# Attention's batch loop written out on all engines, and MoE's h turned once in fp32 instead of twice in two parts

## The diff under test

Attention's batch loop is written out in full on every engine (VectorE, ScalarE, TensorE through one function that lists the steps; GpSimd's loop over the splits of q and k and the loop of the loads likewise), with the same steps in the same order. In MoE, ScalarE writes relu(h) as one fp32 tile; TensorE turns that tile once, with the fp32 identity; ScalarE reads the turned tile into the high part, and VectorE then subtracts that from the turned tile to make the low part.

```diff
             return moved(by_dve, m + HT) - moved(by_dve, HT)
         return sum(dve_takes[x % QT] == by_dve for x in range(m))
 
-    def each_step(engine, step):
-
-        for n in range(TAIL):
-            step(0, n)
-        with engine.Fori(0, B - 1) as b:
-            for n in range(TAIL, HT):
-                step(b, n)
-            for n in range(TAIL):
-                step(b + 1, n)
-                step(b, HT + n)
-        for n in range(TAIL, HT + TAIL):
-            step(B - 1, n)
+    def each_step(step):
+
+        for n in range(B * HT + TAIL):
+            b, at = divmod(n, HT)
+            if b < B:
+                step(b, at)
+            if b and at < TAIL:
+                step(b - 1, HT + at)
 
     x_dram = nc.dram_tensor("x_rows", [N, DM], F32, kind="Internal").ap()
     y_dram = nc.dram_tensor("y_rows", [N + P, DM], F32, kind="Internal").ap()
...
         xs = place("xs", [P, DM], at=ZA)
         xsT_hi = place("xsT_hi", [P, CH, P], F32R)
         xsT_lo = place("xsT_lo", [P, CH, P], F32R)
-        h_hi = place("h_hi", [P, F], F32R)
-        h_lo = place("h_lo", [P, F], F32R)
+        h32 = place("h32", [P, F])
         hT_hi = place("hT_hi", [P, FC, P], F32R)
         hT_lo = place("hT_lo", [P, FC, P], F32R)
         ys = place("ys", [P, DM])
...
 
                 sp.wait_ge(qk_split, 3 * (h - SLOT))
                 load_qk(0, h)
-            with sp.Fori(0, B - 1) as b:
+            for b in range(B - 1):
                 for c in range(PAIRS):
 
                     sp.wait_ge(heads_done, b * H + (2 * c + 2 + AHEAD))
...
 
                 g = r * SLOT + slot
                 pool.wait_ge(qk_loaded[slot], r * (LOADS_QK * 16) + LOADS_QK * 16)
-                if not isinstance(r, int):
+                if r:
 
                     pool.wait_ge(scores_ready, r * (SLOT * QT) + (slot + 1 - SLOT) * QT)
                     pool.sem_inc(waited_pool, 1)
...
                 pool.tensor_tensor(lo[:, :, P:SEG], sinks_k, hi[:, :, P:SEG].bitcast(F32), ALU.subtract)\
                     .then_inc(qk_split, 1)
 
-            for slot in range(1, SLOT):
-                split_qk(0, slot)
-            with pool.Fori(1, B * H // SLOT) as r:
-                for slot in range(SLOT):
-                    split_qk(r, slot)
+            for h in range(1, B * H):
+                split_qk(*divmod(h, SLOT))
 
             def split_win(q):
                 pool.wait_ge(win_staged[q], 16)
...
                 pe.wait_ge(xsT_split, t + 1 + PRIMED)
                 for hf in range(2):
                     pe.wait_ge(w1_split, r * 2 + hf + 1)
-                    pe.wait_ge(h_split, t * 2 + (hf - 1 + H_FREE))
+                    pe.wait_ge(h_moved, t * 2 + (hf - 1 + H_FREE))
                     for c in range(CH):
                         hi = w_hi[:, hf, c * BANK:(c + 1) * BANK]
                         lo = w_lo[:, hf, c * BANK:(c + 1) * BANK]
...
 
             def turn_h(t):
                 for hf in range(2):
-                    for src, banks, free, turned in ((h_hi, HHB, hThi_moved, hhi_turned),
-                                                     (h_lo, HLB, hTlo_moved, hlo_turned)):
-                        pe.wait_ge(h_split, t * 2 + (hf + 1 + H_FREE))
-
-                        pe.wait_ge(free, t * 2 + (hf - 1 + H_FREE))
-                        for k in range(FC // 2):
-                            f = hf * FC // 2 + k
-                            mm = pe.transpose(psum[:, banks[hf], k * P:(k + 1) * P].bitcast(F32R),
-                                              src[:, f * P:(f + 1) * P], ident_r[:])
-                        mm.then_inc(turned, 1)
+                    pe.wait_ge(h_moved, t * 2 + (hf + 1 + H_FREE))
+
+                    pe.wait_ge(hT_split, t * 2 + (hf - 1 + H_FREE))
+                    for k in range(FC // 2):
+                        f = hf * FC // 2 + k
+                        mm = pe.transpose(psum[:, HTB[hf], k * P:(k + 1) * P], h32[:, f * P:(f + 1) * P], ident[:])
+                    mm.then_inc(h_turned, 1)
 
             def down(t, r):
 
                 pe.wait_ge(y_moved, t + PRIMED)
                 for hf in range(2):
-                    pe.wait_ge(hThi_moved, t * 2 + (hf + 1 + H_FREE))
-                    pe.wait_ge(hTlo_moved, t * 2 + (hf + 1 + H_FREE))
+                    pe.wait_ge(hT_split, t * 2 + (hf + 1 + H_FREE))
                     pe.wait_ge(w2_split, r * 2 + hf + 1)
                     for k in range(FC // 2):
                         f = hf * FC // 2 + k
...
                 act.wait_ge(xs_turned, t + 1 + PRIMED)
                 act.copy(xsT_hi[:].rearrange("p c k -> p (c k)"), psum[:, XB, :]).then_inc(xsT_high, 1)
 
-            def relu_high(t):
+            def relu(t):
                 for hf in range(2):
                     act.wait_ge(h_ready, t * 2 + hf + 1)
-                    act.activation(h_hi[:, hf * BANK:(hf + 1) * BANK], psum[:, HB[hf], :], ACT.Relu)\
-                       .then_inc(h_high, 1)
-
-            def hT_high(t):
+                    if not isinstance(t, int) or t:
+                        act.wait_ge(h_turned, t * 2)
+                    act.activation(h32[:, hf * BANK:(hf + 1) * BANK], psum[:, HB[hf], :], ACT.Relu)\
+                       .then_inc(h_moved, 1)
+
+            def hT_highs(t):
                 for hf in range(2):
-                    act.wait_ge(hhi_turned, t * 2 + hf + 1)
+                    act.wait_ge(h_turned, t * 2 + hf + 1)
                     act.copy(hT_hi[:, hf * FC // 2:(hf + 1) * FC // 2, :].rearrange("p c k -> p (c k)"),
-                             psum[:, HHB[hf], :].bitcast(F32R)).then_inc(hThi_moved, 1)
+                             psum[:, HTB[hf], :]).then_inc(hT_high, 1)
 
             w_highs(0, 0, w1_high)
             w_highs(0, 1, w2_high)
             xs_high(0)
-            relu_high(0)
+            relu(0)
             xs_high(1)
             w1_highs(1)
             with act.Fori(0, last) as t:
-                hT_high(t)
+                hT_highs(t)
                 w2_highs(t)
-                relu_high(t + 1)
+                relu(t + 1)
                 xs_high(t + 2)
                 w1_highs(t + 2)
-            hT_high(last)
+            hT_highs(last)
             w2_highs(last)
-            relu_high(last + 1)
-            hT_high(last + 1)
+            relu(last + 1)
+            hT_highs(last + 1)
             w2_highs(last + 1)
...
                                   xsT_hi[:].bitcast(F32).rearrange("p c k -> p (c k)"), ALU.subtract)\
                    .then_inc(xsT_split, 1)
 
-            def relu_low(t):
+            def hT_lows(t):
                 for hf in range(2):
-                    part = slice(hf * BANK, (hf + 1) * BANK)
-                    dve.wait_ge(h_high, t * 2 + hf + 1)
-                    dve.scalar_tensor_tensor(out=h_lo[:, part], in0=psum[:, HB[hf], :], scalar=0.0,
-                                             in1=h_hi[:, part].bitcast(F32), op0=ALU.max, op1=ALU.subtract)\
-                       .then_inc(h_split, 1)
-
-            def hT_low(t):
-                for hf in range(2):
-                    dve.wait_ge(hlo_turned, t * 2 + hf + 1)
-                    dve.tensor_copy(hT_lo[:, hf * FC // 2:(hf + 1) * FC // 2, :].rearrange("p c k -> p (c k)"),
-                                    psum[:, HLB[hf], :].bitcast(F32R)).then_inc(hTlo_moved, 1)
+                    dve.wait_ge(hT_high, t * 2 + hf + 1)
+                    part = slice(hf * FC // 2, (hf + 1) * FC // 2)
+                    dve.tensor_tensor(hT_lo[:, part, :].rearrange("p c k -> p (c k)"), psum[:, HTB[hf], :],
+                                      hT_hi[:, part, :].bitcast(F32).rearrange("p c k -> p (c k)"), ALU.subtract)\
+                       .then_inc(hT_split, 1)
 
             def gated(t):
                 dve.wait_ge(y_ready, t + 1)
...
             w_lows(0, 0, w1_high, w1_split)
             xs_low(0)
             w_lows(0, 1, w2_high, w2_split)
-            relu_low(0)
             xs_low(1)
             w1_lows(1)
             with dve.Fori(0, last) as t:
-                hT_low(t)
+                hT_lows(t)
                 w2_lows(t)
-                relu_low(t + 1)
                 xs_low(t + 2)
                 w1_lows(t + 2)
                 gated(t)
-            hT_low(last)
+            hT_lows(last)
             w2_lows(last)
-            relu_low(last + 1)
             gated(last)
-            hT_low(last + 1)
+            hT_lows(last + 1)
             w2_lows(last + 1)
             gated(last + 1)
...
```

More of the change, by code:

```diff
@@ L144, in program @@
         ident = place("ident", [P, P])
-        ident_r = place("ident_r", [P, P], F32R)
         gates = place("gates", [P, SLOTS + 2])
@@ L258, in program @@
         ident_ready = sem("ident_ready")
-        ident_rounded = sem("ident_rounded")
         cleared = sem("cleared")
@@ L300, in program @@
         h_ready = sem("h_ready")
-        h_high, h_split = sem("h_high"), sem("h_split")
```

(28 more changed lines are left out.)

## The program it belongs to

```python
def _attn_ref(q, k, v, n_sink, window):
    ...
    scores = scale * np.matmul(q, k.transpose(0, 1, 3, 2))
    ...
    scores = np.where(is_sink | in_window, scores, -1000000000.0)
    a = softmax(scores)
    return np.matmul(a, v)

def _moe_ref(x, modality_id, w_gate, modality_bias, w1, w2):
    logits = x @ w_gate + modality_bias[modality_id]
    e_idx = np.argmax(logits, axis=1)
    ...
    for e in range(E):
        mask = e_idx == e
        h = np.maximum(x[mask] @ w1[e], 0.0)
        out[mask] = gate_w[mask, None] * (h @ w2[e])
    return out

def _moe2_ref(x, w_in, w_out):
    h = x @ w_in
    g = h * (1.0 / (1.0 + np.exp(-1.702 * h)))
    return g @ w_out
```

## The kernel as it stood

| what | value |
|---|---|
| time, median of 3 runs | 1230.15 us (1229.55 to 1231.02) |
| time of the profiled execution | 1229.13 us |
| its span | 1227.4 us |
| mean granted clock | 0.961 |
| TensorE matmul busy | 1139.8 us (93%), 6116 instructions |
| VectorE, ScalarE, GpSimd busy | 479.2, 391.7, 274.0 us |
| chain that ended last | PE 86%, DVE 6%, issue 5%, ACT 2%, DMA 1% |
| L751, first matmul of the down-projection of MoE | x208, which is 8 in each of 26 tiles |

### One profiled run, no edit

The page is one execution under the profiler, slowest core; times in us unless marked ns, Lnnn a source line. Parts: engine busy times, 40 slices in busy tenths (PEclk is TensorE's granted clock), DMA queues, the critical chain, the costliest instruction groups (busy, mean ns, idle before and its releaser), DMA issues.

```text
span 1227.4 us, 20342 instructions
## 1 busy us (share of the span) xinstructions
PE 1139.8 (93%) x6116; PEld 965.5 (79%) x6117; DVE 479.2 (39%) x1110; ACT 391.7 (32%) x923; POOL 274.0 (22%) x324
## 2 busy tenths in 40 slices
PE   9979889882599999999995999999999999999998
PEld 8879878782488888888884788888888888888886
DVE  5656646657423324433243532332322322322222
ACT  4656556451222223322232422222222222222211
POOL 8975767500265111211111000000000000000000
PEclk9999989895699999999997899999999999999999
DMA  9965646612511112311114100100100100200000
GB/s 197 219 156 143 162 108 156 201 36 105 198 43 40 37 43 86 136 38 39 43 46 178 33 1 1 69 0 0 68 0 0 68 0 0 68 0 0 35 1 35
DMA packets 54620, 85.63 MB, mean 70 GB/s; under 512 B 7472, under 2 KB 32304, under 8 KB 54064
## 3 DMA queue, kind: packets, MB, share of 16 engines
q1 hardware_dynamic: 50416, 71.50, 20.8%
q0 software_dynamic: 4160, 13.63, 3.3%
HBM read 65.72 MB, written 19.40 MB: 69 GB/s over the span
## 4 chain that ended last, share of the span: by engine, by line
PE 86%; DVE 6%; issue 5%; ACT 2%; DMA 1%; DVEq 0%; ACTq 0%; POOLq 0%; POOL 0%; SPq 0%
PE psum L794 7%; PE psum L795 7%; PE psum L796 7%; PE psum L811 7%; PE psum L812 7%; PE psum L813 7%; PE psum L624 4%; PE psum L722 4%; PE psum L751 4%; PE psum L724 4%; PE psum L753 4%; PE psum L723 4%; PE psum L752 4%; PE psum L736 3%; PE psum L601 2%
## 5 line engine op out<-in xcount | busy, mean ns | idle before, releaser
L1336 DVE TENSOR_TENSOR g<-psum,g 128x512 f32<-128x512 f32 x96 | 66.3, 691 | 312.2 <-ACT g L962 312.2
L962 ACT ACTIVATE g<-psum 128x512 f32<-128x512 f32 x96 | 57.3, 597 | 320.5 <-PE psum L796 320.4
L794 PE MATMUL psum<-x2T,win_hi 128*128 (+1 forms) x384 | 152.9, 398 | 1.4 <-DVE x2T L1328 1.4
L795 PE MATMUL psum<-x2T,win_hi 128*128 (+1 forms) x384 | 152.6, 397 | 0.0
L811 PE MATMUL psum<-w_hi,gT_hi 128*128 128x512 f32 x384 | 152.4, 397 | 0.0
L796 PE MATMUL psum<-x2T,win_lo 128*128 (+1 forms) x384 | 152.3, 397 | 0.0
L812 PE MATMUL psum<-w_lo,gT_hi 128*128 128x512 f32 x384 | 150.4, 392 | 0.0
L813 PE MATMUL psum<-w_hi,gT_lo 128*128 128x512 f32 x384 | 149.7, 390 | 0.0
L624 PE MATMUL psum<-v_sb,pT 128*128 128x80 f32 x704 | 110.6, 277 | 12.8 <-DVE pT L1082 12.5
L851 ACT ACTIVATE probs<-s_msk,negmax 128x260 f32<-128x260 f32 (+1 forms) x192 | 94.8, 494 | 79.3 <-DVE negmax L1070 63.0
L1070 DVE CUSTOM_DVE_ANT_0 s_msk<-psum,mask_sb 128x260 f32<-128x260 f32 (+1 forms) x192 | 77.4, 404 | 100.8 <-PE psum L590 75.5
(11 more groups left out here) (182 smaller groups left out, 2006.3 us busy)
## 6 DMA issues: line engine op xcount, KB each, us to landing
qk_raw<-qkT SPq DMA_DIRECT2D x64, 384.0 KB, 6.3
stage<-w SPq DMA_DIRECT2D x12, 1024.0 KB, 6.0
v_sb<-vR SPq DMA_DIRECT2D x16, 384.0 KB
x_rows<-x_sb SPq DMA_DIRECT2D x16, 384.0 KB, 3.1
x<-y_rows SPq DMA_DIRECT2D x24, 256.0 KB, 3.2
out<-o_out SPq DMA_DIRECT2D x24, 256.0 KB, 2.1
win_raw<-w_in SPq DMA_DIRECT2D x4, 1024.0 KB, 12.1
stage<-w_out SPq DMA_DIRECT2D x4, 1024.0 KB, 6.7
```

Source lines behind the costliest of these rows:

```text
L794: pe.matmul(bank, wh, hi, start=(c == 0), stop=False)
L795: pe.matmul(bank, wh, lo, start=False, stop=False)
```

## Expected

TensorE was taken to bound MoE's loop, a dependent chain through three engines to pace attention. Sum: 1230.15 - 13.1 + 1 - 16.4 + 1 = 1202.6 us; predicted 1202.5 us, range 1196 to 1212.

## Measured

Run time went down by 2.2%.

| kernel | median, us | runs | ratio to before, 95% interval |
|---|---|---|---|
| before | 1230.59 (1229.55 to 1231.45) | 4 | |
| changed | 1202.91 (1202.71 to 1205.01) | 4 | 0.9779 (0.9762 to 0.9796) |

A forecast was written before the change was run, and what follows sets the result against it.

The forecast's parts named there:

- 1 us for new code: Attention: allowance of +1 us for the two passes that now run new code, as longer straight code might cost something.
- 1 us for the last tile: MoE: +1 us taken back because the last tile, set by the split of w2, has no cover for the serial chain.
- The jumps in attention: Attention loop: two backward jumps each show about 6.6 us of issue; written out, both go, -13.1 us.
- The forecast's picture: Attention: no engine is full; a short dependent chain through three engines sets the pace, so one engine's pause pauses all.
- The turn of h: MoE on TensorE: eight fp32 transposes take 0.70 us against 1.33 us for 16, saving 0.63 us in 26 tiles, 16.4 us.
- The serial chain behind the turn: MoE: ScalarE's copy (0.6 us) and VectorE's subtraction (0.7 us) in series, hidden by 5.9 us of up-projection and xs turn.
- Code fetch as the way to end slower: ScalarE's or VectorE's straight code stalls 6.6 us at a time; five or more stalls give 1235 us; chance of slower 0.04.

## Afterwards

### Why the prediction was right, and which of its terms were off

The kernel went from 1230.6 to 1202.9 us, and 1202.5 us was forecast. Both causes that the forecast named are shown, and they add up: ScalarE's pauses at two backward jumps in attention, worth 13.6 to 15.9 us by the runs, and a cheaper turn of h on TensorE in each of MoE's 26 tiles, worth 13.3 us. That the total came out within half a microsecond is in part luck. The forecast gave attention 12.1 us (two pauses of 6.55 us less 1 us for new code) and MoE 15.4 us (16.4 us less 1 us for the last tile); attention gave 14.5 us behind its first batch, 2.4 us more, and MoE gave 13.3 us, 2.1 us less.

**The jumps in attention: right, and it is ScalarE's jump alone.** The forecast took two pauses of about 6.6 us off. With attention written out and MoE left alone the kernel took 1214.9 us beside 1230.8. In the traces of the kernel before and the changed one, MoE's first gather of rows begins 13.0 us earlier, or 14.5 us counted from the end of the first batch. With the loop over batches put back on ScalarE alone the changed kernel took 1217.9 us, with pauses of 6.0 and 6.2 us; with loops put back on TensorE, VectorE, GpSimd and the load queue, but not on ScalarE, it took 1204.3 us. So ScalarE's pause was the price to within 1.4 us, and the other engines only waited for it. The forecast's picture, that in attention a pause of one engine stops all, held for ScalarE; to write out all five loops was not needed.

**What makes the pause.** A backward jump on ScalarE is not dear by itself: with ScalarE's part as a loop over half batches, with six jumps, the kernel took 1204.3 us. With idle instructions added, it still took 1203.8 us at 284 records (instructions in the trace) a pass, and 1216.6 us at 356 records, with a pause at each jump. There one of the two queues of instruction fetches, q14, carried 40 packets between 20 and 216 us, against 12 at 284 records. The kernel before shows the same sign at its jump, in the queue's row from 83.0 to 90.4 us:

```profile
q14 instruction: 2, 0.02, 0.8%
```

Two packets of 8 KB were fetched while ScalarE stood, the second 4.8 us after the pause began, and the pause ended 1.3 us behind that packet's end. With 356 records a pass, a packet came 4.9 us after the jump in the long pause (6.5 us), and about 1 us after it in the short ones (2.5 to 3.0 us), where the DMA engines were nearly idle: what is long is the wait for the packet. The queue serves other engines too, so that these packets were ScalarE's is read from their times alone. This agrees with the Trainium skill, "Runtime: NRT & Kernel Launch", section "Instruction fetch mechanics": a taken branch whose target is not in the engine's small instruction store has to wait for a fetch. The same section says that TensorE's store is the largest. The trace agrees: the queue q8 (5 packets from 20 to 216 us with TensorE's loop kept, 12 or 13 with it written out) brought nothing from 90 to 216 us before, while TensorE looped over a whole batch of over 800 matmuls and weight loads. What stays open is the bound. A pass of 275 records on ScalarE pauses (jump at record 326) and one of 284 does not (jump at 311), and VectorE, with 298 records and its first jump at record 366, had no more than 0.4 us of issue in the run that kept its loop. Length in records alone is thus not the rule; whether the place of the jump or the body's place across fetched blocks is, no run tested.

**The cost of longer straight code: allowed for, and not there.** The forecast gave 1 us for the passes that now run new code. They took 59.4 us each, no more than the 59.6 us between the jumps before, so that term was 0. The passes between VectorE's copies of the router's logits, which end a batch, fell by 6.9 us (66.3 to 59.4) and 7.8 us (67.2 to 59.4), 1.6 us more than the two pauses themselves. Where that comes from is open: TensorE's granted clock was 0.96 in the pass behind a pause and 1.00 in the passes without, but that pass took only 0.2 us longer. Against that, the first batch ended 1.5 us later in the profiled run (85.5 against 84.0 us), but this place moves by 3 us between runs with the same attention code, so it says nothing of the change.

**The turn of h: the mechanism right, its size too large.** The step that was mis-sized is the price of a turn. The forecast read four fp32 turns of xs as 0.35 us, from their start to the start of the next matmul, and doubled it to 0.70 us for eight; eight take 0.79 us, where the sixteen turns of two parts took 1.33 us. What stands between two starts is not in proportion to the number, and a turn more costs 0.106 us (each turn made twice: 22.1 us for 208 more), not 0.0875. A pass of MoE's loop fell by 0.51 us (12.80 to 12.29), not by 0.63. Over 26 tiles that is 13.3 us, not 16.4, and the trace has exactly that between the first gather and the first load of the feed-forward (359.1 to 345.9 us).

**The serial chain behind the turn: right, hidden.** ScalarE's copy and VectorE's subtraction now stand one behind the other before the second product, and the forecast had the up-projection cover them. With the subtraction made three times, about 3 us longer in each of 26 tiles, the kernel took 4.9 us more, not 78. The 1 us that was taken back for the last tile was not needed: its wait for the split of w2 went from 5.4 to 5.8 us.

**Code fetch as the way to end slower: did not occur.** The forecast's way to end slower was that straight code stalls like a jump. Fetched instructions in straight code never stopped ScalarE or VectorE in attention: the waits of both in the changed kernel hold no issue. ScalarE's, 20 to 220 us:

```profile
ACT probs L835 <- DVE negmax L1054: 49.5, 85, 6.0
ACT pT L851 <- PE psum L591: 27.9, 56, 1.5
```

The sum as measured in the traces is -13.0 ahead of MoE and -13.3 in it, 26.2 us of span; the medians differ by 27.7 us. The 1.5 us between the two are what the profiled execution of the kernel before lay under its median (1229.1 against 1230.6 us), and its first batch ended 1.5 us earlier. Without the first batch attention gave 14.5 us, and with MoE's 13.3 us that makes 27.8 us.

### What to carry to other kernels

At a loop's end, look at which engine comes back late: here it was one of five, and to write out that engine's loop, or to halve its body, gives what writing out all of them gives. To price a short burst, do not scale the distance between two starts; take the difference between two burst lengths. Small operations that sit in one block on the critical engine are worth spreading over steps with room: six of them, moved within the last batch, gave 5.8 us.

### What the runs showed of the hardware

- A backward jump on ScalarE cost nothing visible when the first jump stood at record 154 or 311 of its program (counted in instructions of the trace), and made a pause of 6.0 to 6.6 us when it stood at 326 or 389. Behind the first, the pauses of the last case were only 2.5 to 3.0 us, at a DMA share of 0.01 to 0.04 against 0.63 to 0.82 in the long ones. VectorE's first jump, at record 368 before and 366 with its loop kept, had 0.4 us of issue, which the kernel's time does not show.
- One VectorE operation on 128x192 fp32 took 1.91 us while GpSimd was splitting q and k (busy 4.79 of the 7.2 us from 203.0 to 210.2), and 0.35 us later in the batch. It ended 0.2 us after a GpSimd operation of 1.80 us that had begun 0.1 us before it (207.19 and 207.30 us), and the next one, of 1.84 us, began and ended likewise beside the next of GpSimd's. That GpSimd's work is what made them slow is so read from the times, and was not tested by itself.
- 144 idle semaphore increments a pass on ScalarE cost the kernel nothing (1203.8 against 1204.3 us without them).
